# Gated delta attention and two mixtures of experts: a reordered prologue, wider constant products, later fetches of V and Q

**Profile.** The page is one execution under the profiler, slowest core; times in us unless marked ns, Lnnn a source line. Parts: engine busy times, 40 slices in busy tenths (PEclk is TensorE's granted clock), DMA queues, the critical chain, the costliest instruction groups (busy, mean ns, idle before and its releaser), DMA issues.

```text
span 1296.0 us, 29582 instructions
## 1 busy us (share of the span) xinstructions
PE 1249.2 (96%) x12138; PEld 1043.4 (81%) x12138; DVE 708.8 (55%) x1150; ACT 514.8 (40%) x882; POOL 577.1 (45%) x624
## 2 busy tenths in 40 slices
PE   5699999999999999999999999999999999999997
PEld 5688888877788778888877888888888888898886
DVE  7757665557555466554755556522364454625442
ACT  2323432353423444235432354333443344635442
POOL 2357334854249442494436834344454243323322
PEclk8699999999999999999999999999999999999998
DMA  7156324544255432544334333345454216434411
GB/s 241 35 135 205 107 80 130 182 127 74 69 145 160 139 76 72 153 154 140 67 111 125 101 107 74 90 115 189 128 106 138 103 39 212 153 140 133 144 34 31
DMA packets 69315, 154.41 MB, mean 119 GB/s; under 512 B 12306, under 2 KB 28601, under 8 KB 67785
## 3 DMA queue, kind: packets, MB, share of 16 engines
q1 hardware_dynamic: 63976, 141.04, 37.3%
q0 software_dynamic: 4352, 10.45, 2.5%
q10 hardware_dynamic: 864, 1.18, 0.5%
HBM read 139.59 MB, written 11.28 MB: 116 GB/s over the span
## 4 chain that ended last, share of the span: by engine, by line
PE 88%; DMA 4%; DVE 3%; issue 2%; ACT 1%; POOL 1%; SPq 1%; POOLq 0%; DVEq 0%; ACTq 0%
PE bank L1348 11%; PE bank L1350 10%; PE bank L1349 10%; PE bank L1335 10%; PE bank L1336 10%; PE bank L1337 10%; PE bank L1690 7%; PE bank L1705 3%; PE bank L1706 3%; PE bank L1712 3%; PE bank L1303 2%; PE bank L1262 2%; PE bank L1698 2%; PE bank L1153 1%; PE bank L1286 1%
## 5 line engine op out<-in xcount | busy, mean ns | idle before, releaser
L479 POOL TENSOR_TENSOR wsl<-raw,wsh 128x768 fp32r<-128x768 f32 x133 | 245.3, 1845 | 413.1 <-ACT wsh L609 413.0
L894 DVE SCALAR_TENSOR_TENSOR hl<-bank,hh 128x512 fp32r<-128x512 f32 x192 | 132.4, 690 | 385.3 <-ACT hh L613 382.4
L613 ACT ACTIVATE hh<-bank 128x512 fp32r<-128x512 f32 x192 | 114.8, 598 | 535.4 <-PE bank L1337 535.4
L1348 PE MATMUL bank<-hh,wsh 128*128 128x512 f32 x576 | 236.7, 411 | 0.9 <-DVE tmp L924 0.9
L1350 PE MATMUL bank<-hl,wsh 128*128 128x512 f32 x576 | 225.9, 392 | 0.0
L1349 PE MATMUL bank<-hh,wsl 128*128 128x512 f32 x576 | 225.6, 392 | 0.0
L1335 PE MATMUL bank<-xhl,wsh 128*128 128x512 f32 x576 | 224.3, 389 | 1.0 <-DMA xhl<-xhl 1.0
L1337 PE MATMUL bank<-xhl,wsl 128*128 128x512 f32 x576 | 224.1, 389 | 0.0
L1336 PE MATMUL bank<-xhl,wsh 128*128 128x512 f32 x576 | 224.1, 389 | 0.0
L609 ACT ACTIVATE wsh<-raw 128x768 fp32r<-128x768 f32 x192 | 160.7, 838 | 16.2 <-DMA raw<-in_w_soft 16.1
L1348 PEld LDWEIGHTS bank<-hh,wsh 128*128 128x128 f32 x576 | 108.4, 188 | 26.8 <-issue 2.3
(11 more groups left out here) (210 smaller groups left out, 1962.0 us busy)
## 6 DMA issues: line engine op xcount, KB each, us to landing
raw<-in_w_soft SPq DMA_DIRECT2D x192, 384.0 KB, 3.1
rawT<-in_w_top SPq DMA_DIRECT2D x64, 384.0 KB, 5.6
QP<-in_q SPq DMA_DIRECT2D x12, 512.0 KB, 7.1
pb<-p_scratch SPq DMA_DIRECT2D x24, 256.0 KB, 3.7
kT<-in_k SPq DMA_DIRECT2D x5, 1024.0 KB, 5.7
vN<-in_vn SPq DMA_DIRECT2D x6, 768.0 KB, 4.8
kN<-in_kn SPq DMA_DIRECT2D x6, 768.0 KB, 5.4
sq<-in_ks SPq DMA_DIRECT2D x5, 768.0 KB, 5.2
```

Of the source, the lines that this page charges most:

```text
L479: nc.gpsimd.tensor_tensor(wsl[:, n % WB, :], raw[:, n % RB, :], f32(wsh[:, n % WB, :]), ALU.subtract).then_inc(wlp_ok, 1)
L613: nc.scalar.activation(hh[:, n % 2, :], ps_h[n % 2][:, :], ACT.Relu).then_inc(hi_ok, 1)
L894: nc.vector.scalar_tensor_tensor(out=hl[:, n % 2, :], in0=ps_h[n % 2][:, :], scalar=0.0, in1=f32(hh[:, n % 2, :]), op0=ALU.max, op1=ALU.su ...
L1348: nc.tensor.matmul(o, wsh[:, w, cols], hh[:, n % 2, :], start=(f == 0), stop=False)
```

**Starting point.**

| what | value |
|---|---|
| median of 3 runs | 1292.83 us (1291.25 to 1293.67) |
| the profiled execution | 1297.74 us, its span 1296.0 us |
| TensorE busy | 1249.2 us, 96% of the span |
| VectorE, ScalarE, GpSimd busy | 55%, 40%, 45% |
| inversion of chunk 0 on VectorE (L268, L271) | from 16.61 to 39.94 us |
| L809 TT transpose, then L812 Dn transpose | 39.97 us for 1.95; 41.78 us for 2.00 |
| sums of squares of chunk 1 (L760, L762) | 1.71 and 0.96 us |
| masking of the four score blocks (L853) | 2.81 us from 46.40, 2.81 us from 53.78 |
| norms of chunk 1 (L766 to L780) | seven operations, 51.89 to 53.75 us |
| last low half of chunk 0's output (L842) ends | 70.98 us |
| first up product (L1335) | 75.59 us |
| TensorE's wait at L1370 after 80 us | 0.9 us, once |
| TensorE's wait at L1386 after 80 us | 1.3 us, once |

**Task.**

```python
def _attn_ref(q, k, v, beta):                    # 4 x 8 heads, 768 tokens, head size 48
    k_n = k / (np.linalg.norm(k, axis=-1, keepdims=True) + 1e-06)
    for t in range(S):
        y[:, :, t] = einsum('bhd,bhde->bhe', q[:, :, t], state)
        v_old = einsum('bhde,bhd->bhe', state, kt)
        state = state + bt * einsum('bhd,bhe->bhde', kt, vt - v_old)

def _moe_ref(x, domain_probs, w1, w2):           # 3072 tokens x 384, 4 experts of 1024, every token by every expert
    p = domain_probs / (domain_probs.sum(-1, keepdims=True) + 1e-09)
    for e in range(E):
        out += p[:, e:e + 1] * (np.maximum(x @ w1[e], 0.0) @ w2[e])

def _moe2_ref(x, expert_emb, tau, w1, w2):       # 8 experts, each token by the one with the best cosine logit
    logits = xn @ en.T / tau
    expert_idx = np.argmax(logits, axis=1)
    out[mask] = gate_w[mask, None] * (np.maximum(x[mask] @ w1[e], 0.0) @ w2[e])

reference = _moe2_ref(_moe_ref(_attn_ref(q, k, v, beta)))
```

**Modification.** In the prologue the second half of the first squares and of the first keys is fetched from ScalarE's queue. ScalarE rounds three weight blocks instead of four ahead of `move_early`, and the fourth after the second correction products; the square root for chunk 1 comes after the first outputs. On VectorE the four maskings come directly after the transposes, and the sums, norms and scaling of chunk 1 move behind them. `wide_solved(0, i)` waits for half i of the corrections alone. The products of ones have 512 columns instead of 128, 14, 14 and 15 of them at the three places, and 2, 3 and 4 more at three new places. In the main loop the fetches of K and its other layout come one and two slots sooner, V three slots and Q one slot or none later, `values` runs behind the inversion instead of ahead of it, and the logits are transposed one slot later.

```diff
@@ sync
-                sp.dma_start(sq[:, NPAIR:NU, :], ks_d[0, :, NPAIR:NU, :]).then_inc(sq_in, 16)
...
-        load_k(0)
+        first_keys(sp, 0, k_first)
...
-                if s == 4 + late:
+                if s == 3 + late:
                     load_k(t + 2)
-                if s == 7 + late:
+                if s == 5 + late:
                     load_kn(t + 2)
-                if a == 16:
+                if a == 19:
                     load_v(t + 2)
-                if a in (19, 21):
-                    load_q(sp, t + 2, (a - 19) // 2)
+                if a in (20, 21):
+                    load_q(sp, t + 2, a - 20)
@@ gpsimd
             if a == INV_SLOT and t + 2 < NC:
-                values(t + 2)
                 start_inverse(pool, nc.gpsimd, t + 2)
                 invert(pool, nc.gpsimd, t + 2)
+                values(t + 2)
@@ scalar
+        act.dma_start(sq[:, NPAIR:NU, :], ks_d[0, :, NPAIR:NU, :]).then_inc(sq_in, 16)
+        first_keys(act, 8, k_in[0])
         squares(0)
         norm_root(0)
         raw_products()
         squares(1)
-        for n in range(EARLY):
+        for n in range(EARLY - 1):
             w_high(n)
         move_early(0, 0)
         first_products(0)
         move_early(0, 1)
-        norm_root(1)
         second_products(0)
+        w_high(EARLY - 1)
         for ch in range(NCH):
             for i in range(2):
                 wide_deltas(ch, i)
             for i in range(2):
                 wide_x_high(ch, i)
+            if ch == 0:
+                norm_root(1)
@@ vector, norms
+            if c == 0:
+                dve.wait_ge(b_in, 16)
@@ vector
-        dve.wait_ge(b_in, 16)
         norms(0)
...
         back(0)
+        for v in range(VN):
+            masked(0, v)
         sums(1)
-        for v in range(2):
-            masked(0, v)
-        norms(1)
-        for v in range(2, VN):
-            masked(0, v)
         for i in range(2):
             wide_first_state(i)
-        for v in range(2):
-            system(1, v)
         for i in range(2):
             wide_residual(i)
         for i in range(2):
             wide_x_low(0, i)
-        for v in range(2, VN):
+        norms(1)
+        for v in range(2):
             system(1, v)
         for i in range(2):
             wide_x_low(1, i)
+        for v in range(2, VN):
+            system(1, v)
         for i in range(2):
             wide_state(i)
@@ tensor
         def wide_solved(ch, i):
             if ch == 0:
                 pe.wait_ge(copied, 2)
-                pe.wait_ge(yy_ok, NCH)
+                pe.wait_ge(yy_ok, i + 1)
...
         def keep_clock(b, count):
             for _ in range(count):
-                nc.tensor.matmul(b[:, 0:P], ones[:, :], ones[:, :], start=True, stop=True)
+                nc.tensor.matmul(b[:, :].rearrange("p (r n) -> p r n", n=P), ones[:, :],
+                                 ones[:, :].unsqueeze(1).to_broadcast([P, 4, P]), start=True, stop=True)
...
-        keep_clock(bank[4], 30)
+        keep_clock(bank[4], 14)
...
         pe.wait_ge(inv_step, INV_STEPS - 14)
-        keep_clock(bank[3], 55)
+        keep_clock(bank[3], 14)
         first_products(0)
+        keep_clock(bank[3], 2)
         second_products(0)
+        keep_clock(bank[3], 3)
         for i in range(2):
             wide_solved(0, i)
...
         for i in range(2):
             wide_recalled(i)
+        keep_clock(bank[3], 4)
         for i in range(2):
             wide_solved(1, i)
...
         pe.wait_ge(xl_ok, UN)
-        keep_clock(bank[1], 60)
+        keep_clock(bank[1], 15)
...
-                if s == ROUTE + SUB:
+                if s == ROUTE + SUB + 1:
                     turn_logits(t - 1)
```

More of the change, by code:

```diff
@@ L288, in move_features @@
             eng.dma_start(dst, src).then_inc(x_mv, 16)
+    def first_keys(eng, a0, arrived):
+        half = NPAIR * NCH * HALF // 2
+        eng.dma_start(kT[:, 0, a0:a0 + 8, :, :].rearrange("p a c n -> p (a c n)"),
+                      k_d[0, :, a0 // 8 * half:a0 // 8 * half + half]).then_inc(arrived, 16)
     def load_q(eng, c, hh2):
@@ L312, in load_k @@
                 sp.wait_ge(ch_mm, UN * (c - 1))
[L313 to L319, removed]
+            sp.dma_start(kT[:, c % 2, :, :, :].rearrange("p a c n -> p (a c n)"), k_d[c]).then_inc(k_in[c % 2], 16)
         def load_v(c):
```

**Outcome.** Faster: a run takes 0.77% less time than it did.

| | before | after |
|---|---|---|
| median of 4 runs | 1292.78 us (1291.25 to 1293.67) | 1285.12 us (1281.91 to 1286.16) |
| ratio | | 0.9923, 95% interval 0.9901 to 0.9945 |
| profiled execution, its span | 1297.74, 1296.0 us | 1284.44, 1282.7 us |
| first up product of the main loop | 75.59 us | 67.68 us |
| from there to the first up product of the second mixture (L1690, L1695) | 943.2 us | 939.2 us |

The profiled execution of the kernel before, 1297.74 us, is slower than any of its four timed ones, so a length read from one trace is good to a few microseconds only. The forecast was 1285.0 us.

The account below looks back on a forecast made before the run. TensorE was taken to bound the kernel from 80 us on, so only the prologue could gain: 8.0 + 1.3 - 1.0 - 0.5, or 7.8 us, giving 1285.0 us, with a range of 1281.5 to 1288.5.

Parts of the forecast that it names:

- the wait that was named: Prologue, behind the inversion: ScalarE stands 13.87 us at the fourth weight block, landing at 47.5, while TensorE idles 6.00 us.
- first state copy sooner: Prologue: with the fourth block moved, VectorE's masks and sums are the next limit; copy near 52.1 instead of 60.12, 8.0 sooner.
- scaling ahead of the residuals taken out: Prologue, ahead of the second solve: 1.29 us of scaling ahead of the residuals goes, counted as 1.3 gained.
- norms and scaling ahead of the last low halves: Prologue: norms (1.9) and scaling (1.3) now stand ahead of the last low halves and give about 1 us back.
- low clock while VectorE works: Prologue, from 50 to 53 us: TensorE may fall to the low clock again, put at 0.5 us lost.
- first up product sooner, in all: Prologue's sum: 8.0 + 1.3 - 1.0 - 0.5, or 7.8 us gained.
- the loop: Main loop: the later transpose saves at most the one 0.9 us wait; V and Q have more than ten slots to arrive.
- The rival that was feared: Loop: late V, `values` behind inversion delay weights' low parts 3 us at four chunk borders, about 1297 us; slower given 0.03.
- The fetches: First fetches, prologue: either way by half a microsecond, since two queues now share the same bandwidth.

**Why the prediction was right, and where its sum was off.**

**The main cause is the wait that was named: ScalarE's fourth weight block.** The prediction said that ScalarE, which works in order, stands 13.87 us at a weight block that lands late, and that everything behind the inversion of the first chunk hangs on that stream. With the whole change but this block put back where it was, the kernel was as slow as before (ratio 0.9988, 0.9963 to 1.0012). With it moved, two groups of runs gave 0.9923 and 0.9919, some 10 us. In the trace of the whole change the second correction products begin at 43.82 us instead of 50.19, and the first product of the main loop at 67.68 instead of 75.59.

**Moving the block is needed, but it isn't the whole gain.** Alone it gave a ratio of 0.9973 (0.9952 to 0.9994), 3.5 us. From the end of the inversion (start of the transpose L809) to the first state copy the kernel before took 20.15 us, with the block moved alone 15.38, with all of the change but products of ones as narrow as before 13.90, with everything 12.73. The move is worth 4.8 us here, the rest of the prologue's edits, VectorE's new order among them and not taken apart, 1.5, and the products of ones, which keep the clock up, 1.2. Each figure is from one trace; four kernels that left the block in place took 20.07 to 20.24 us. While the block holds the path they shorten nothing: with everything but the move it was 20.07 us.

**Term by term.**

| step of the prediction | forecast | measured |
|---|---|---|
| first state copy sooner | 8.0 us | 8.33 us: 7.42 behind the inversion, 0.91 ahead of its end |
| scaling ahead of the residuals taken out | 1.3 | 0.17 |
| norms and scaling ahead of the last low halves | -1.0 | -0.16 |
| low clock while VectorE works | -0.5 | 0 |
| four products of ones ahead of the second solve | not in the sum | -0.46 |
| first up product sooner, in all | 7.8 | 7.91 |
| the loop | at most 0.9 | 4.0 in the first two traces |

- The 8.0 us were to be gained on VectorE's path behind the inversion, and 7.42 were. That VectorE holds this path once the block is moved was right: it works without a pause from the transposes to the state copy. Its sums took 3.14 us there instead of the 2.7 of the sum. The other 0.91 us had no term, and no edit is shown to have brought them: with an untouched prologue another trace began the same transpose 1.08 us sooner than that of the kernel before.
- The scaling term was read wrong. Its 1.29 us stood between the state copies and the residuals (V less what the state recalls, L832 and L836), but the residuals also wait for the recalled products of TensorE; with the scaling gone, VectorE stands 1.22 us for them. From the first state copy to the first residual it was 3.67 us and is 3.50.
- Norms and scaling fit into time in which VectorE waited for the second solve chain anyway: from that solve to the end of the last low half it was 5.93 us and is 6.09.
- The clock didn't fall, thanks to the products of ones in the gaps. With the narrow ones 0.72 and 0.60 were granted from 45 to 55 us and the way to the first state copy was 1.2 us longer.
- The first residual to the second solve went from 1.26 to 1.72 us: the four products of 512 columns (1.04 us) end just ahead of that solve. With them left out it was 1.27.

The errors cancelled, and 7.8 against 7.91 us flatters the sum. So does 1285.0 against 1285.12 us: by the ratio the gain was 10 us, and what the prologue doesn't explain came from the loop, which the sum held for untouched.

**The term that was missing: the length of TensorE's program.** The prediction held the loop for untouched but for one wait. Yet the kernel before pauses in it, 2.31 and 2.16 us ahead of the output products, with no release that the profile shows. Five kernels with a TensorE program of the old length (the one before, three variants, and the whole change padded with 93 tiny products) have two or three such pauses near the same places of the program, 3.9 to 6.3 us in all. Of five with the shorter program, in which 43 or 52 wide products stand for 145 narrow ones, four have none above 0.5 us and one has a single one of 1.32 us. Padding alone brought three of them back (5.6 us) and made the loop 942.9 us instead of 939.0; the ratio went from 0.9919 and 0.9923 to 0.9942, with intervals that overlap. Widening alone gave 0.9969 (0.9955 to 0.9983), 4.0 us, of which the trace puts only 1.4 us into the prologue. So some 2 to 3 of the 10 us come from a shorter program, an estimate from these figures. The pauses are not all that makes the loop's length: in their place can come waits for the state on VectorE (at most 1.53 us at once in the kernel after, 3.45 in the one with the block put back), and the loops of the five short programs took 937.4 to 944.8 us, those of the five long ones 941.2 to 946.6, one trace of each.

Why a place in the program should pause is shown by the instruction queue in part. It moves TensorE's loop along in about 72 blocks of 0.02 MB. All 15 pauses above 0.6 us (14 in the long programs, one in a short one) end 1.0 to 1.5 us after such a block has ended. That is no chance: only 4% of the loop's time lies so far behind a block. In 12 of them the block had begun 2.2 to 2.6 us ahead of the pause's end; in the other three it had begun 3.7, 5.2 and 6.3 us ahead, and took 2.62, 4.14 and 5.11 us instead of about 1. This fits an engine that waits for its own instructions, and a longer or shorter program moves where a block falls. The Trainium skill, in "Runtime: NRT & Kernel Launch", section "Instruction fetch mechanics", says that the sequencer fetches its program by a DMA queue of its own in blocks of 16 KiB, and that this is mostly hidden. The trace agrees with the blocks' size and with "mostly": at most three blocks of some 72 in the loop show. No run here varied the fetch itself, and why it comes late at just these blocks stays open.

**The rival that was feared did not come.** Slower by late V scaling on GpSimd: with only the loop's part made the ratio was 0.9990 (0.9964 to 1.0015), with only that part undone 0.9924 beside 0.9919. That rules out the 12 us that the forecast feared, 3 at each of four chunk borders, but a microsecond or two either way is beyond these runs. The later transpose of the logits removed its 0.9 us wait, and 1.4 us at the drain of the accumulators came instead.

**The fetches.** Their halves took 6.5 and 6.8 us over two queues against 6.1 over one, and the first Gram product began 0.33 us later (7.84 instead of 7.51), within the half microsecond that was allowed. But it goes one way: the first Gram product began between 6.89 and 7.51 us in the four traces with one queue, and between 7.57 and 8.06 in the six with two. The Trainium skill, in "DMA: Bandwidth & Descriptors", section "Issuing engines are not separate DMA queues", says that transfers issued by different engines share the same 16 DMA engines and save only issue time. The trace agrees: over the first 10 us 1.96 MB moved at a mean of 196 GB/s in the kernel before and in the one after.

**What to carry to other kernels.**

Look for work off the critical path that stands in an in-order engine's stream ahead of work on it: its wait, 13.87 us here, is paid by all that follows, and shortening other engines' lists brought nothing here until it was moved. What moving it gains is not the wait's length but what the next limit leaves, 4.8 us alone and 7.4 with VectorE's list and the clock seen to. Ahead of taking an operation out of a sum, ask which second wait ends at the same place; the 1.29 us of scaling hid behind 1.22 us of products. When an edit changes how many instructions an engine has, compare the "issue" pauses of the two traces far behind the edit as well, and look at the instruction queue's blocks just ahead of them. And take the same stretch from a second trace with the edit absent: here an untouched prologue differed by 1 us.

**What the hardware showed besides.**

- Pauses of 0.65 to 2.8 us on TensorE come and go with the number of instructions far ahead of them: 93 products of 32 columns at 12.8 to 15.2 us brought back pauses at 313, 473 and 641 us. Each of the 15 that were found ended 1.0 to 1.5 us behind a block of the instruction queue.
- The granted clock in the rows can't be trusted for the first microseconds. The kernel before shows 1.00 from 0 to 15 us, but its first 30 products of 128 columns took 113 ns each (3.38 us), against 59 ns each at 71 us (60 in 3.52), also at 1.00: the first ones ran at the speed of the 1.2 GHz level. Its Gram products came at 46 to 49 in a microsecond from 8 to 11 us and at 40 in the 0.4 us from 12.9 us. The kernel with the block moved alone ran the same products at 47 and 46 in a microsecond from 9 to 11 us, where its rows say 0.50.
- With narrow products of ones at the start, the clock for the Gram products differed from trace to trace: the transpose behind the scaling (L801) began at 13.47, 13.51, 14.61 and 14.85 us in four kernels. The two sooner ones had their first Gram product at 7.28 and 7.26 us, the two later ones at 7.51 and 7.82. With wide ones it began between 12.79 and 13.88 us in six.
